# Attention sums turned back by transposing DMAs instead of TensorE

## The diff under test

ACT writes the weighted sums as two planes of 16-bit halves (the lower and the upper halves of the fp32 words), a DMA with transpose turns each of the four 128 x 128 blocks of halves, and POOL puts the halves together again, adds the two parts and multiplies by the inverse sums. The transposes on PE and the reduction on DVE are gone. What PE waited for before it wrote a PSUM bank again was the reduction; now it is ACT's copy. SP issues the first two transfers of a head among the moves of parts and the third behind the reload of the cluster rows. POOL finishes two pairs of a head between the ranking and the choice of clusters of a later head.

```diff
+        planes = [gate[:, i * PAIR:(i + 1) * PAIR].bitcast(U16).rearrange("p (h n) -> p h n", h=2) ...]
+        turned_planes = [conv_all[:, i * PAIR:(i + 1) * PAIR].bitcast(U16).rearrange("p (h t n) -> p h t n", h=2, t=2) ...]
+        joined_planes = joined_flat[:].bitcast(U16).rearrange("p (t n h) -> p t n h", t=2, h=2)
+        joined_parts = joined_flat[:].rearrange("p (t n) -> p t n", t=2)
 @block.sync
+            def turn_planes(h, m):
+                r = NT // 2 * h + m
+                sp.wait_ge(weighted_out, r + 1)
+                sp.sem_inc(passed_sp, 1)
+                if not (isinstance(h, int) and h == 0):
+                    sp.wait_ge(planes_joined, r - 2)
+                sp.sem_inc(passed_sp, 1)
+                sp.dma_start(turned_planes[m].rearrange("p h t n -> p (h t) n"),
+                             planes[m].rearrange("p h n -> p (h n)"), transpose=True).then_inc(planes_turned[m], 16)
 def head(g, par, first=False, last=False):
-                for dst, src in (*high_parts(par), *low_rows(par)):
+                for i, (dst, src) in enumerate((*high_parts(par), *low_rows(par))):
                     sp.dma_start(dst.bitcast(F32), src.bitcast(F32)).then_inc(parts_moved[par], 16)
+                    if i in (1, 3) and not first:
+                        turn_planes(h - 2, i // 2)
                 ... (store and reload of the cluster rows)
+                if not first:
+                    turn_planes(h - 2, 2)
 after the last head, behind load_pair(1)
+            for h in (NH - 2, NH - 1):
+                for m in range(NT // 2):
+                    turn_planes(h, m)
 @block.gpsimd
-            def choose(h):
+            def choose(h, between=None):
                 pool.tensor_tensor(rank_of[:], is_best[:], ...)
+                if between:
+                    between()
                 pool.wait_ge(rank_chosen, h + 1)
-            def normalize(g, par, b, m):
+            def finish(g, par, b, m):
-                pool.wait_ge(parts_added, r + 1)
+                pool.wait_ge(planes_turned[m], 16 * h + 16)
                 pool.wait_ge(sums_guarded, 2 * h + 2)
+                pool.tensor_copy(joined_planes, turned_planes[m].rearrange("p h t n -> p t n h")
+                                 ).then_inc(planes_joined, 1)
+                pool.wait_ge(planes_joined, r + 1)
+                pool.tensor_tensor(both_parts[:], joined_parts[:, :, 0:D], joined_parts[:, :, D:P], ALU.add
+                                   ).then_inc(parts_added, 1)
+                pool.wait_ge(parts_added, r + 1)
                 pool.tensor_tensor(x[...], both_parts[:], inv_sum[par]..., ALU.mult).then_inc(pair_done, 1)
+            def finish_rest(g, par, b):
+                finish(g, par, b, 1)
+                finish(g, par, b, 2)
+            def pair_of_heads(g, b, b_ahead, last=False):
+                choose(2 * g, between=None if b_ahead is None else lambda: finish_rest(g - 2, 1, b_ahead))
                 low_qk(g, 1); scale_qk(g + 1, 0); split_v(g, 0)
+                finish(g - 1, 0, b, 0)
+                choose(2 * g + 1, between=lambda: finish_rest(g - 1, 0, b))
                 low_qk(g + 1, 0); scale_qk(g + 1, 1); split_v(g, 1)
+                finish(g - 1, 1, b, 0)
 @block.scalar
             def take_weighted(h, par, m):
-                nc.scalar.copy(weighted_T[:], bank(pair_bank(par, m), PAIR)).then_inc(weighted_out, 1)
+                act.wait_ge(planes_turned[m], 16 * h)
+                nc.scalar.copy(planes[m], bank(pair_bank(par, m), PAIR).bitcast(U16).rearrange("p (n h) -> p h n", h=2)
+                               ).then_inc(weighted_out, 1)
 @block.vector
-            def add_parts(h, par, m): ...  and its three calls in a head
 @block.tensor
-                        pe.wait_ge(parts_added, ...)
+                        pe.wait_ge(weighted_out, ...)
-            def turn_back(h, par, m): ...  and its three calls in a head
```

More of the change, by code:

```diff
@@ L29 @@
 BF16 = mybir.dt.bfloat16
+U16 = mybir.dt.uint16
 ALU = mybir.AluOpType
@@ L120, in build @@
         v_parts = [sb(f"v_parts{i}", [P, NT, 2, D], F32R) for i in range(2)]
-        weighted_T = sb("weighted_T", [P, PAIR])
+        joined_flat = sb("joined_parts", [P, PAIR])
         row_sum = [sb(f"row_sum{i}", [P, NT]) for i in range(2)]
@@ L124, in build @@
         inv_sum = [sb(f"inv_sum{i}", [P, NT]) for i in range(2)]
-        both_parts = [sb(f"both_parts{i}", [P, 2, D]) for i in range(2)]
+        both_parts = sb("both_parts", [P, 2, D])
         x = sb("x", [P, B, NT, DM])
@@ L197, in build @@
         gate = sb("gate", [P, S])
+        planes = [gate[:, i * PAIR:(i + 1) * PAIR].bitcast(U16).rearrange("p (h n) -> p h n", h=2)
+                  for i in range(NT // 2)]
+        turned_planes = [conv_all[:, i * PAIR:(i + 1) * PAIR].bitcast(U16).rearrange("p (h t n) -> p h t n", h=2, t=2)
+                         for i in range(NT // 2)]
+        joined_planes = joined_flat[:].bitcast(U16).rearrange("p (t n h) -> p t n h", t=2, h=2)
+        joined_parts = joined_flat[:].rearrange("p (t n) -> p t n", t=2)
         gated = qk_scaled
@@ L250, in build @@
         weighted_out = sem("weighted_out")
-        turned_back = sem("turned_back")
+        planes_turned = [sem(f"planes_turned_{i}") for i in range(NT // 2)]
+        planes_joined = sem("planes_joined")
         parts_added = sem("parts_added")
@@ L476, in _ @@
                 sp.dma_start(V_raw[i * R:(i + 1) * R, :], V).then_inc(mix_loaded, 16)
-            with sp.Fori(1, NH // 2 - 1) as g:
+            head(1, 0)
+            head(1, 1)
+            with sp.Fori(2, NH // 2 - 1) as g:
                 head(g, 0)
@@ L594, in choose @@
                                    ALU.is_equal).then_inc(clusters, 1)
-            def normalize(g, par, b, m):
+            def finish(g, par, b, m):
                 h = 2 * g + par
                 r = NT // 2 * h + m
-                pool.wait_ge(parts_added, r + 1)
+                pool.wait_ge(planes_turned[m], 16 * h + 16)
                 pool.wait_ge(sums_guarded, 2 * h + 2)
                 pool.sem_inc(passed_pool, 1)
-                pool.tensor_tensor(x[:, b, 2 * m:2 * m + 2, bass.ds((h - b * H) * D, D)],
-                                   both_parts[(NT // 2 * par + m) % 2][:],
+                pool.tensor_copy(joined_planes, turned_planes[m].rearrange("p h t n -> p t n h")
[4 more added lines that the diff above has]
+                pool.wait_ge(parts_added, r + 1)
+                pool.tensor_tensor(x[:, b, 2 * m:2 * m + 2, bass.ds((h - b * H) * D, D)], both_parts[:],
                                    inv_sum[par][:, 2 * m:2 * m + 2].unsqueeze(2).broadcast_to([P, 2, D]),
@@ L617, in split_v @@
                                    ALU.subtract).then_inc(v_split, 1)
-            def pair_of_heads(g, b, last=False):
-                choose(2 * g)
-                normalize(g - 1, 0, b, 0)
+            def finish_rest(g, par, b):
[3 more added lines that the diff above has]
+                choose(2 * g, between=None if b_ahead is None else lambda: finish_rest(g - 2, 1, b_ahead))
                 low_qk(g, 1)
@@ L624, in pair_of_heads @@
                     scale_qk(g + 1, 0)
-                normalize(g - 1, 0, b, 1)
                 split_v(g, 0)
-                normalize(g - 1, 0, b, 2)
-                choose(2 * g + 1)
-                normalize(g - 1, 1, b, 0)
+                finish(g - 1, 0, b, 0)
+                choose(2 * g + 1, between=lambda: finish_rest(g - 1, 0, b))
                 if not last:
@@ L632, in pair_of_heads @@
                     scale_qk(g + 1, 1)
-                normalize(g - 1, 1, b, 1)
                 split_v(g, 1)
-                normalize(g - 1, 1, b, 2)
+                finish(g - 1, 1, b, 0)
             pool.wait_ge(scale_set, 2)
@@ L648, in _ @@
             scale_qk(1, 1)
[L649 to L652, removed]
+            pair_of_heads(1, 0, None)
+            with pool.Fori(2, H // 2 + 1) as g:
+                pair_of_heads(g, 0, 0)
+            pair_of_heads(H // 2 + 1, 1, 0)
+            with pool.Fori(H // 2 + 2, NH // 2 - 1) as g:
+                pair_of_heads(g, 1, 1)
+            pair_of_heads(NH // 2 - 1, 1, 1, last=True)
             def low_A(q, k):
@@ L720, in prepare @@
                         low_A(q, k)
+            last_pair = NH // 2 - 1
+            finish_rest(last_pair - 1, 1, B - 1)
             sum_first()
-            for m in range(NT // 2):
-                normalize(NH // 2 - 1, 0, B - 1, m)
+            finish(last_pair, 0, B - 1, 0)
             for i in range(len(FIRST_BLOCKS)):
                 first_high_A(i)
+            finish(last_pair, 0, B - 1, 1)
+            finish(last_pair, 0, B - 1, 2)
             for i in range(len(FIRST_BLOCKS)):
@@ L731, in _ @@
             for m in range(NT // 2):
-                normalize(NH // 2 - 1, 1, B - 1, m)
+                finish(last_pair, 1, B - 1, m)
             low_B(1)
@@ L794, in take_weighted @@
```

(21 more changed lines are left out.)

## The computation

```python
mask = q_assign[:, :, :, None] == k_assign[:, :, None, :]      # nearest of 16 centroids
scores = np.where(mask, scale * np.matmul(q, k.transpose(0, 1, 3, 2)), -1e9)
attn = np.exp(scores - np.max(scores, axis=-1, keepdims=True))
attn = attn / (np.sum(attn, axis=-1, keepdims=True) + 1e-09)
out = np.matmul(attn, v)
```

## The kernel as it stood

| | |
|---|---|
| median of three runs | 662.92 us |
| profiled execution: its own time, span | 661.96 us, 660.1 us |
| PE busy | 650.6 us (99%) |
| DVE busy | 468.3 us (71%) |
| ACT busy | 418.0 us (63%) |
| POOL busy | 285.6 us (43%) |
| share of PE in the chain that ended last | 90% |

### Its profile

One profiled execution on the slowest core, in us unless ns is written; L12 is line 12 of the kernel. 1 busy time (PEld: TensorE's weight loads), 2 busy tenths in 40 slices (PEclk: granted clock), 3 DMA queues, 4 the chain that ended last, 5 costly groups with the idle time before them and its releaser, 6 DMA issues.

```text
span 660.1 us, 12945 instructions
## 1 busy us (share of the span) xinstructions
PE 650.6 (99%) x4218; PEld 608.8 (92%) x4218; DVE 468.3 (71%) x819; ACT 418.0 (63%) x884; POOL 285.6 (43%) x339
## 2 busy tenths in 40 slices
PE   8899999999999999999999999999999999999998
PEld 8799999999999999989999899999999999999986
DVE  7899999999999987864444765444543478767565
ACT  7788888888888787754444454355443347556554
POOL 3556666555566343265555555777754100000000
PEclk9999999999999999999999999999999999999999
DMA  5765544555553321011222222111221212222322
GB/s 138 178 157 142 128 124 120 132 143 150 145 136 102 90 96 49 17 49 65 71 76 80 67 71 71 65 65 65 64 65 33 67 46 65 65 65 64 129 81 95
DMA packets 36238, 59.85 MB, mean 91 GB/s; under 512 B 7968, under 2 KB 14336, under 8 KB 36192
## 3 DMA queue, kind: packets, MB, share of 16 engines
q1 hardware_dynamic: 35968, 59.03, 32.0%
q10 hardware_dynamic: 224, 0.23, 0.1%
HBM read 36.72 MB, written 4.62 MB: 63 GB/s over the span
## 4 chain that ended last, share of the span: by engine, by line
PE 90%; DVE 5%; DMA 2%; issue 2%; ACT 1%; SPq 0%; DVEq 0%; ACTq 0%
PE psum L1720 20%; PE psum L1690 16%; PE psum L1612 10%; PE psum L1578 10%; PE psum L1590 9%; PE psum L1652 9%; PE psum L1738 8%; PE psum L1553 3%; DMA rawA<-in_moe_w_in 2%; PE psum L1762 2%; PE psum L1623 2%; PE psum L1533 1%; DVE neg_max L1179 1%; DVE k_A L1419 1%; DVE x L1382 1%
## 5 line engine op out<-in xcount | busy, mean ns | idle before, releaser
L1190 DVE TENSOR_TENSOR probs_T_lo<-psum,probs_T_hi 128x384 fp32r<-128x384 f32 x192 | 97.4, 548 | 4.4 <-ACT probs_T_hi L789 4.4
L1179 DVE TENSOR_REDUCE neg_max<-psum 128x1 f32<-128x768 f32 x96 | 91.3, 952 | 9.1 <-PE psum L1578 6.1
L779 ACT ACTIVATE probs<-psum,neg_max 128x768 f32<-128x768 f32 x96 | 87.6, 913 | 5.3 <-DVE neg_max L1179 4.6
L1590 PE MATMUL psum<-identity,probs 128*128 128x128 f32 x576 | 79.4, 274 | 2.4 <-DVE probs_T_lo L1190 2.4
L1612 PE MATMUL psum<-probs_T_hi,v_parts 128*128 128x256 f32 x288 | 79.2, 305 | 0.0
L701 POOL TENSOR_TENSOR k_B<-rawB,q_B 128x512 fp32r<-128x512 f32 x32 | 42.4, 1325 | 70.2 <-ACT q_B L859 70.2
L1612 PE MATMUL psum<-probs_T_lo,v_parts 128*128 128x256 f32 x288 | 72.3, 281 | 0.0
L1578 PE MATMUL psum<-k_A,q_A 128*128 128x512 f32 x192 | 69.9, 367 | 0.9 <-issue 0.5
L1590 PEld LDWEIGHTS psum<-identity,probs 128*128 128x128 f32 x576 | 65.3, 140 | 3.8 <-issue 3.2
L1578 PE MATMUL psum<-k_B,q_B 80*128 80x512 f32 x192 | 60.7, 340 | 0.0
L789 ACT CAST probs_T_hi<-psum 128x384 fp32r<-128x384 f32 x96 | 46.0, 479 | 22.4 <-PE psum L1590 21.4
(11 more groups left out here) (232 smaller groups left out, 1867.5 us busy)
## 6 DMA issues: line engine op xcount, KB each, us to landing
rawB<-in_moe_w_ch SPq DMA_DIRECT2D x32, 256.0 KB, 2.6
k_A<-qk_hi SPq DMA_DIRECT2D x30, 192.0 KB, 4.3
rawA<-in_moe_w_ch SPq DMA_DIRECT2D x16, 256.0 KB, 3.0
qk_raw<-in_moe_w_ch SPq DMA_DIRECT2D x16, 256.0 KB, 3.2
rawA<-in_moe_w_in SPq DMA_DIRECT2D x16, 256.0 KB, 3.0
rawB<-in_moe_w_out SPq DMA_DIRECT2D x16, 256.0 KB, 2.7
qk_raw<-in_q SPq DMA_DIRECT2D x16, 192.0 KB, 3.2
v_raw<-in_v SPq DMA_DIRECT2D x16, 192.0 KB, 2.4
```

The costliest lines, as they stand in the source:

```text
L779: nc.scalar.activation(probs[s][:], psum[:, s * 2 * BANK:s * 2 * BANK + S], ACT.Exp, bias=neg_max[:, i % 4:i % 4 + 1], scale=1.0, accum_ou ...
L1179: nc.vector.tensor_reduce(neg_max[:, i % 4:i % 4 + 1], psum[:, s:s + S], AX.X, ALU.max, negate=True).then_inc(maxed, 1)
L1190: nc.vector.tensor_tensor(lo[:, t0:t1, cols], bank(b, (t1 - t0) * P).rearrange("p (t n) -> p t n", n=P), hi[:, t0:t1, cols].bitcast(F32), ...
L1590: last = nc.tensor.transpose(psum[:, at:at + P], probs[i % 2][:, t * P:(t + 1) * P], identity[:])
```

## On the chip

Change in run time: +1.4%.

The changed kernel takes 672.15 us (median, 669.98 to 673.34) against 662.72 us for the kernel before beside it: 1.0144 times as long, with a 95% interval of 1.0122 to 1.0165. It is slower by 9.4 us where I forecast 6.9 us faster; the profiled execution's span grew by 10.0 us, from 660.1 to 670.1.

A forecast was written before the change was run, and what follows sets the result against it. The prediction took the attention stage to be bound by TensorE (PE busy for all 40.00 us from 100 to 140 us). Its sum was 662.9 - 10.6 + 4, about 656 us, with a range of 650 to 672.

The forecast's parts named there:

- PE's saving: Attention stage: two transposes per pair leave PE, 0.22 us on the chain for each of 48 pairs, at most 10.6 us.
- GpSimd: Between ranking and choice: finishing a pair takes about 1.6 us with waits; two just fit into 3.5 us of idle time.
- the waiting of a head: Queue shared by transfers, moves of parts and cluster rows: some 0.3 us of waiting per head, 4 us in all.
- The other side that I named: GpSimd's pair takes 2.5 us, cluster rows come late, PE waits 1.5 us in 14 heads: about 673 us; slower 0.29.
- the two slow suspects in that sentence: GpSimd's strided 16-bit copy or the transposing transfer, either slower than estimated, so that a pair takes 2.5 us.

## Review

### Why the prediction was wrong

The main cause: the two transposing transfers that SyncE issues among the moves of a head make the store of the cluster rows land late, and PE waits for those rows at the next head's first score. With these two transfers left out, and GpSimd's and ScalarE's work as in the changed kernel, the time fell from 672.15 to 659.56 us, 0.33% below the kernel before. That these transfers cost the time is shown by that run; that they do it through the store is read from the traces. The one run that was to test it, with the store issued from ScalarE's queue (671.04 us), put a new wait on ScalarE and does not settle it.

- **Half right: PE's saving.** I took 0.22 us for each of 48 pairs, 10.6 us, off a stage in which PE was busy for 40 of 40 us, and put the whole of it into the sum. The 96 matmuls are gone, but with the early transfers left out a head takes 14.28 us instead of 14.61: of the 0.66 us that a head should save, half is there. Where the other half goes, 4.6 us in 14 heads, is not shown. PE's waits of over 0.15 us in these heads, all for VectorE, grew only from 0.2 to 1.0 us; VectorE and ScalarE were busy for 36.50 and 36.09 of the 40 us from 100 to 140 in that run, so shorter waits for them may make up the rest.

- **What was right: GpSimd.** I estimated 1.6 us for finishing a pair and said that two just fit into the 3.5 us between ranking and choice. A pair takes 0.67 + 0.47 + 0.41 us and the waits between them, 1.7 us, and the idle time there fell from 48.8 to 7.9 us. Cutting most of that work out gave 668.7 us, 3.4 of the 9.4 us lost, with runs that overlap those of the changed kernel. It is at most a second cause, not the main one.

- **The step that failed: the waiting of a head.** I put 0.3 us a head, 4 us in all, for transfers that share a queue with the moves and the cluster rows, without a row for it, and set it against the full 10.6 us. By the same reckoning the measured loss is 1.13 us a head (15.08 us against 14.61 less 0.66), 15.8 us in 14 heads. With the 9.2 us that the transposes should have given back in those heads, the 3.1 us by which the part behind the last reload grew and 0.3 us at the start, that is the 10.0 us by which the span grew (15.8 - 9.2 + 3.1 + 0.3). PE's idle time before the first scores of those heads is only 4.7 of the 15.8 us (waits of 1.62, 1.51, 0.72, 0.45 and 0.43 us). That this is near my 4 us is luck. What the sum left out came with it: at most 5.1 us through a slower clock behind two of these waits, and the 4.6 us of saving that did not appear even without the early transfers. Some 1.4 us stay open.

- **The mean hides where it happened.** The first four of the 14 intervals between the reloads took 65.0 us against 58.3 before, which is all by which the 14 heads got longer; the other ten took 146.1 against 146.3, so that there the saving and the losses cancel. In the first of the four the store itself was late, issued 1.04 us behind ScalarE's copy of the rows, because SyncE was still issuing moves; the wait of 1.62 us followed.

- **What I should have read.** The path from the turned cluster rows to the first score had little room: in one head of the kernel before, the store was issued at 139.56 us, its reload 1.68 us behind, k_B's reload at 141.59 landed about 2.0 us later at 143.6, and the score began at 144.3. That is 0.7 us of room, and 0.2 less once one pair's transposes are taken out of it. The two transfers moved the end of the moves from 3.4 us ahead of the store to 0.3 us in the mean, and from the store to k_B's reload it is then 2.8 us in the mean, against 2.0; the longest was 3.5. So 0.8 us of delay stand against 0.5 us of room. Setting the new issues into that sequence would have given the 0.3 us of waiting something to rest on. It would not have given the 1.13 us, and the 1.2 us of a transposing issue stood in no row of the kernel before.

- **The other side that I named came out at the right size for the wrong reason.** I gave 673 us for a pair that takes GpSimd 2.5 us and overruns the 3.5. It takes 1.7. Of the two slow suspects in that sentence it was the transposing transfer, and it acted through the store of the cluster rows, not through GpSimd's choice: in the head with the longest way from store to reload GpSimd had the rows ready at 144.8 us and PE turned them at 145.14, right behind its work before.

- **It is the transposing form, not the bytes.** Plain copies of the same 128 KB at the same place took 660.57 us, and in pieces of 256 bytes, with as many packets as the transposing form and 66.2% of the engines' time against 67.7%, 662.76 us. The Trainium skill, on the page "Advanced Engine Details and Errata", section "X-Bar Transpose (TRN2)", says that transposing DMAs are as fast as regular ones on this chip. From issue to landing the traces agree: a median of 2.7 us over all 48, and 3.15 for the 28 among the moves, against 3.5 for the plain copies and 3.7 in pieces. But an issue holds SyncE for 1.2 us where the plain copy holds it for 0.48, and 28 of them make some 11.6 us of the time. The longer issue is the likely part of it: the later SyncE was through with its moves, the longer the way from store to reload, over all four forms of these transfers (2.05 us without them, 2.28, 2.48, 2.81). How much comes from packets that the engines held for up to 2.1 us, which happened twice in 14 heads, was not separated.

- **A slower clock came behind waits.** After two of the longest waits, PE having been busy for 0.38 and 0.60 us of 2 us, the granted clock averaged 0.50 to 0.63 of full for 4 to 6 us. Summed over these stretches of 2 us (0.48 + 0.37 + 0.30 + 0.50 + 0.50 + 0.40, times 2 us) that is at most 5.1 us of PE's full speed, about a third of the 15.8 us. It does not follow every such wait: behind 1.36 us at the last head, and behind 1.60 us in the kernel before (at 20 us), the clock stayed full. With the early transfers left out it was full in the profiled execution; in three of that variant's ten runs it averaged 0.992 to 0.996, and these took 661.86 to 663.19 us, the other seven 658.48 to 659.71. The four runs of the changed kernel averaged 0.987 to 0.994.

- **What is open.** Of the 3.1 us behind the last reload, where the last two heads' six transfers are turned in one go, 2.5 us are seen as waits of PE: 0.81 us for x and 0.82 us for the low parts, which the kernel before does not have, and 1.36 us instead of 0.46 before the first score of the last head.

### What to carry to other kernels

Work that is taken off the busiest engine and given to the DMA queue has to be costed in that queue's own sequence: list its issues between two events that the busy engine waits for, add the new ones with their issue time, and compare the shift with the room that the last arrival has. A transposing DMA is not a copy in that list. And a wait of PE can cost more than itself when the clock falls behind it: here one of 1.51 us was followed by about 6 us at half the clock. Last, look at the heads one by one: here a mean over 14 hid that all by which the heads got longer lies in four of them.

### What the runs showed of the hardware that I had not expected

- A transposing transfer of 128 x 512 halves between SBUF buffers held SyncE for 1.19 to 1.83 us of issue (median 1.21) and landed 2.4 to 5.5 us after the issue began (median 2.7); a plain copy of the same bytes held it for 0.48 us and landed after 3.5 us in the median, in pieces of 256 bytes 0.64 and 3.7.
- Moving the store of the cluster rows to another queue left its landing at 2.1 us in the median, against 1.7 us when no early transfers ran.
- ScalarE wrote 512 16-bit halves out of PSUM, taking every second half, in 0.589 us, and GpSimd wove two planes together at 0.665 us for 512; neither strided form was slower than estimated.
